# PReLU in the first layer of a three-stage kernel: two Relu parts on ScalarE, joined on VectorE, with three places for y

## The edit

The PReLU moves into the first layer.

Each quarter q of each step gets its PReLU before it is stored: ScalarE writes Relu(h) into one of four new tiles `pos` and Relu(-h) over `gt`; VectorE joins them as `pos - alpha * gt` in one instruction; the store goes from `pos`. The second layer's three PReLU instructions per tile go. To make room, y has three places instead of four and no buffer for T2: T2 is made over B22, B21 is loaded where B12/T1 was, and B22 is loaded a second time, where T3 was. The split of B22 and T4 moves from the last pair of a block to the first pair of the next.

```diff
-        yb = [at(f"yb{q}", 98 + 4 * q, [2, TOK]) for q in range(4)]
-        t2_buf = at("t2_buf", 200, [2, TOK])
+        yb = [at(f"yb{i}", 102 + 4 * i, [2, TOK]) for i in range(3)]
+        pos = [at(f"pos{i}", (98, 200, 202, 204)[i], [TOK]) for i in range(POS)]
...
             def load_y(n, q):
...
+                    place = (0, 1, 1, 2)[q]
...
+                elif q == 2 and n < LAST:
+                    sp.wait_ge(yop_lo[T1], n + 1)
+                    sp.wait_ge(t2_made, n + 1)
...
+            def load_b22(n):
+                sp.wait_ge(yop_lo[T3], n + 1)
+                sp.dma_start(yb[0][:, :, :], y_dram[2 * n + 1][:, 2:4, :]).then_inc(yb_loaded[0], 16)
...
-            def store_g(n, i, q, made):
-                sp.wait_ge(made, s + 1 if q == 0 else A_STEPS + s + 1)
-                sp.dma_start(dst[:, q, :], gt[i % 2][:, q, 0:width(n)]).then_inc(gt_stored[i % 2][q], 16)
+            def store_g(n, i, q):
+                k = result(n, i - i % 2, i, q)
+                sp.wait_ge(g_made, k + 1)
+                sp.dma_start(dst[:, q, :], pos[k % POS][:, 0:width(n)]).then_inc(g_stored[k % POS], 16)
...
+                    for q in (0, 3, 1, 2):
                         for i in (pair, pair + 1):
+                            store_g(n, i, q)
+                        if 0 < n < LAST and pair == 2 and q != 2:
+                            load_y(n + 1, {0: 0, 3: 1, 1: 3}[q] if n + 1 < LAST else {0: 0, 3: 2, 1: 1}[q])
+                        if n == 0 and pair == 4 and q != 2:
+                            load_y(1, {0: 0, 3: 1, 1: 3}[q])
+                        if n < LAST - 1 and pair == 6 and q == 0:
+                            load_y(n + 1, 2)
+                        if n < LAST - 1 and pair == 6 and q == 3:
+                            load_b22(n + 1)
...
             def keep_p1(n, i):
...
-                    act.wait_ge(gt_stored[i % 2][2], 16 * (s // 2))
+                    act.wait_ge(g_made, 8 * (s // 2) - 1 + i % 2)
...
+            def parts(n, i, q):
+                s = STEPS * n + i
+                k = result(n, i - i % 2, i, q)
+                one = gt[i % 2][:, q, 0:width(n)]
+                if q == 0:
+                    act.wait_ge(prod_done[3], A_STEPS + s + 1)
+                    if s >= 2:
+                        act.wait_ge(g_made, 8 * (s // 2 - 1) + i % 2 + 1)
+                    src = bank[BANKS_XYZ[i % 2][0]][:, 0:width(n)]
+                else:
+                    act.wait_ge((None, c12_ready, c21_ready, c22_ready)[q], A_STEPS + s + 1)
+                    src = one
+                if k >= POS:
+                    act.wait_ge(g_stored[k % POS], 16 * (k // POS))
+                nc.scalar.activation(pos[k % POS][:, 0:width(n)], src, ACT.Relu)
+                last = nc.scalar.activation(one, src, ACT.Relu, scale=-1.0)
+                last.then_inc(c11_ready if q == 0 else parts_ready, 1)
...
+# ScalarE, one pair: parts q=2 of the pair before; keep_p1 a, b; (first pair: B22, T4 of this block);
+# (hand-over: B11, T2, T1); parts q=0; (hand-over: B21); parts q=3; (hand-over: T3); parts q=1
...
+            def prelu(n, i, q):
+                k = result(n, i - i % 2, i, q)
+                f = i if q < 2 else i + STEPS
...
+                one = pos[k % POS][:, 0:width(n)]
+                nc.vector.scalar_tensor_tensor(out=one, in0=tile(n, i, q), scalar=minus_alpha[:, f:f + 1], in1=one,
+                                               op0=ALU.mult, op1=ALU.add).then_inc(g_made, 1)
...
                     c22(n, a)
                     c22(n, b)
+                    prelu(n, a, 0)
+                    prelu(n, b, 0)
+                    if hand_over:
+                        operand_lo(n + 1, B21)
                     c12(n, a)
                     c12(n, b)
+                    prelu(n, a, 3)
+                    prelu(n, b, 3)
                     if hand_over:
                         operand_lo(n + 1, T3)
-                        operand_lo(n + 1, B22)
                     c21(n, a)
                     c21(n, b)
-                    if hand_over:
-                        operand_lo(n + 1, T4)
+                    prelu(n, a, 1)
+                    prelu(n, b, 1)
+                    prelu(n, a, 2)
+                    prelu(n, b, 2)
```

More of the change, by code:

```diff
@@ L55, in attention_bilinear_prelu @@
     G_SLOTS, O_SLOTS = 4, 5
+    POS = 4
     PREP_EARLY = 3
@@ L160, in attention_bilinear_prelu @@
         yop_half = [at(f"yop_half{j}", op_at[j], [2, 2, HALF], F32R) for j in range(OPS)]
-        yb = [at(f"yb{q}", 98 + 4 * q, [2, TOK]) for q in range(4)]
-        t2_buf = at("t2_buf", 200, [2, TOK])
-        w_raw = [at(f"w_raw{i}", 98 + 12 * i, [2, TOK]) for i in range(2)]
-        w_sum = at("w_sum", 102, [4, 2 * P])
+        yb = [at(f"yb{i}", 102 + 4 * i, [2, TOK]) for i in range(3)]
+        w_raw = [at(f"w_raw{i}", 102 + 8 * i, [2, TOK]) for i in range(2)]
+        w_sum = at("w_sum", 106, [4, 2 * P])
+        pos = [at(f"pos{i}", (98, 200, 202, 204)[i], [TOK]) for i in range(POS)]
         gt = [at(f"gt{i}", 184 + 8 * i, [4, TOK]) for i in range(2)]
@@ L170, in attention_bilinear_prelu @@
         wo2 = [at(f"wo2_{i}", wo2_at[i], [2, 2, TOK], F32R) for i in range(STEPS)]
-        g_raw = [at(f"g_raw{i}", 98 + 4 * i, [2, TOK]) for i in range(G_SLOTS)]
+        g_raw = [at(f"g_raw{i}", (102, 106, 110, 200)[i], [2, TOK]) for i in range(G_SLOTS)]
         g_hl_at = [144 + 8 * i for i in range(O_SLOTS)]
         g_hl = [at(f"g_hl{i}", g_hl_at[i], [2, 2, TOK], F32R) for i in range(O_SLOTS)]
-        neg = at("neg", 200, [2, TOK])
         o_sb = [at(f"o_sb{i}", 184 + 8 * i, [TS, TOK]) for i in range(2)]
@@ L188, in attention_bilinear_prelu @@
         alpha_sb = at("alpha_sb", 206.5, [FB])
+        minus_alpha = at("minus_alpha", 206.5625, [FB])
         row_max = [at(f"row_max{i}", 206.625 + 0.125 * i, [CH]) for i in range(2)]
@@ L251, in attention_bilinear_prelu @@
         y_stored = [sem(f"y_stored{i}") for i in range(2)]
-        yb_loaded = [sem(f"yb_loaded{q}") for q in range(4)]
+        yb_loaded = [sem(f"yb_loaded{i}") for i in range(3)]
         t1_made = sem("t1_made")
@@ L270, in attention_bilinear_prelu @@
         c22_ready = sem("c22_ready")
-        gt_stored = [[sem(f"gt{i}_stored{q}") for q in range(4)] for i in range(2)]
+        parts_ready = sem("parts_ready")
+        g_made = sem("g_made")
+        g_stored = [sem(f"g_stored{i}") for i in range(POS)]
+        alpha_negated = sem("alpha_negated")
         wo_loaded = [sem(f"wo_loaded{i}") for i in range(OPS)]
@@ L275, in attention_bilinear_prelu @@
         g_loaded = [sem(f"g_loaded{i}") for i in range(G_SLOTS)]
-        neg_ready = sem("neg_ready")
-        g_ready = sem("g_ready")
         g_hi_ready = sem("g_hi_ready")
@@ L322, in operand, with loads, result @@
         def operand(n, j):
+            place = {B11: 0, T2: 2, T1: 1, B21: 1, T3: 0, B22: 2 if n == 0 else 0, T4: 1}[j]
             if n < LAST:
[L324 to L330, removed]
+                return yop[j], yb[place][:, :, :]
+            place, side = {B11: (0, 0), T2: (1, 0), T1: (0, HALF), B21: (2, 0), T3: (0, 0), B22: (2, HALF), T4: (2, 0)}[j]
+            return yop_half[j], yb[place][:, :, side:side + HALF]
+        def loads(place, n, again=False):
+            if place == 0:
+                return 1 if n == 0 else 2 * n + (1 if again else 0)
+            if place == 1:
+                return 2 * n + 1 + (1 if again else 0)
+            return n + 1
+        RESULTS = [(i, q) for q in (0, 3, 1, 2) for i in range(2)]
+        def result(n, pair, i, q):
+            return 2 * 4 * (4 * n + pair // 2) + RESULTS.index((i - pair, q))
         def weight_parts(i):
@@ L411, in load_y @@
             def load_y(n, q):
+                if n == LAST:
+                    if q in (1, 3):
+                        return
+                    place = q
+                else:
+                    place = (0, 1, 1, 2)[q]
                 if n == 0:
@@ L415, in load_y @@
                     sp.wait_ge(w3o_lo_ready, FA)
-                else:
-                    sp.wait_ge(yop_lo[T4], n)
-                    sp.wait_ge(t2_made, n)
+                    if q == 2:
+                        sp.wait_ge(yop_lo[T1], 1)
+                        sp.wait_ge(t2_made, 1)
+                elif q == 2 and n < LAST:
+                    sp.wait_ge(yop_lo[T1], n + 1)
+                    sp.wait_ge(t2_made, n + 1)
+                elif place == 0:
+                    sp.wait_ge(yop_lo[B22], n)
+                    sp.wait_ge(yop_lo[T3], n)
+                elif place == 1:
+                    sp.wait_ge(yop_lo[T4], n)
+                else:
+                    sp.wait_ge(yop_lo[T2], n)
+                    sp.wait_ge(t3_made, n)
+                    sp.wait_ge(t4_made, n)
                 if n == 1:
@@ L421, in load_y @@
                 t, h = q % 2, q // 2
-                if n < LAST or t == 0:
-                    sp.wait_ge(y_stored[t], 16 * (n + 1))
```

(148 more changed lines are left out.)

## What the kernel has to compute

```python
# attention in chunks of 64 gives x; then, with 4608 tokens, d_model 512:
a = x @ w1; b = x @ w2            # d_ff 1024
y = ((a * b) @ w3) @ w_out        # (phase A)
h = y @ w_in                      # (phase B, first layer) d_ff 2048
g = np.maximum(h, 0.0) + alpha * np.minimum(h, 0.0)   # PReLU, one alpha per column of h
out = g @ w_out2                  # (phase B, second layer)
```

## Where the time went without the edit

| | |
|---|---|
| median of 3 runs | 1457.28 us (1451.95 to 1457.63) |
| the profiled execution's own time | 1456.42 us |
| its span | 1454.6 us |
| TensorE matmul busy | 1404.4 us (97%) |
| VectorE busy | 797.4 us (55%) |
| ScalarE busy | 432.1 us (30%) |
| GpSimd busy | 267.0 us (18%) |
| granted TensorE clock, mean | 0.99 |

### One profiled run, no edit

How to read it: one execution, slowest core, us unless ns; L and a number is a source line. 1 busy time by engine, 2 the same in 40 slices (tenths; PEclk the granted TensorE clock), 3 DMA queues, 4 the chain that set the end, 5 groups by cost and what they waited for, 6 DMA issues and landing times.

```text
span 1454.6 us, 21399 instructions
## 1 busy us (share of the span) xinstructions
PE 1404.4 (97%) x8592; PEld 1166.6 (80%) x8592; DVE 797.4 (55%) x1124; ACT 432.1 (30%) x711; POOL 267.0 (18%) x208
## 2 busy tenths in 40 slices
PE   7889999999999999999999999999799999999998
PEld 5668878788788888888887888888788888888887
DVE  5877765865745523444236353535396566566550
ACT  4754422423321233434323131312122222222221
POOL 2233321312312100144452111101700000000000
PEclk9999999999999999999999999999999999999999
DMA  7564755555445646454353424233653333333330
GB/s 275 190 227 187 247 175 194 190 182 189 153 160 171 238 152 204 156 179 147 116 171 134 167 109 165 105 136 138 225 160 130 130 127 98 123 128 119 131 101 29
DMA packets 96419, 231.05 MB, mean 159 GB/s; under 512 B 9920, under 2 KB 16064, under 8 KB 92608
## 3 DMA queue, kind: packets, MB, share of 16 engines
q1 hardware_dynamic: 87536, 181.45, 37.0%
q10 hardware_dynamic: 8784, 48.24, 9.4%
HBM read 144.71 MB, written 84.93 MB: 158 GB/s over the span
## 4 chain that ended last, share of the span: by engine, by line
PE 83%; DVE 4%; DMA 3%; issue 1%; POOL 1%; SPq 1%; ACT 1%; ACTq 0%; DVEq 0%; POOLq 0%
PE bank L702 27%; PE bank L706 26%; PE bank L703 26%; DMA ab_dram<-ga_w 2%; DVE xop L1282 1%; DMA g_half<-gt 1%; PE bank L745 1%; PE bank L731 1%; PE bank L720 1%; DMA yb<-y_dram 0%; DVE ga_u L1414 0%; DVE row_max L1297 0%; DVE ga_u L1419 0%; DVE row_sum L1306 0%; DVE ga_w L1404 0%
## 5 line engine op out<-in xcount | busy, mean ns | idle before, releaser
L1506 DVE TENSOR_TENSOR gt<-bank,gt 128x512 f32<-128x512 f32 (+1 forms) x200 | 124.6, 636 | 205.3 <-PE bank L706 163.4
L702 PE MATMUL bank<-wo,g_hl 128*128 128x512 f32 x576 | 224.1, 389 | 0.0
L703 PE MATMUL bank<-wo,g_hl 128*128 128x512 f32 x576 | 224.1, 389 | 0.0
L706 PE MATMUL bank<-wo,g_hl 128*128 128x512 f32 x576 | 224.1, 389 | 0.0
L702 PE MATMUL bank<-yop,wop 128*128 128x512 f32 x448 | 174.4, 389 | 1.2 <-DVE gt L1506 1.2
L706 PE MATMUL bank<-yop,wop 128*128 128x512 f32 x448 | 174.3, 389 | 0.0
L703 PE MATMUL bank<-yop,wop 128*128 128x512 f32 x448 | 174.3, 389 | 0.0
L1282 DVE TENSOR_TENSOR g_hl<-g_raw,g_hl 128x1024 fp32r<-128x1024 f32 x72 | 88.2, 1225 | 135.5 <-ACT g_hl L1224 135.5
L1224 ACT CAST g_hl<-g_raw 128x1024 fp32r<-128x1024 f32 x72 | 75.5, 1049 | 266.6 <-PE bank L706 245.4
L702 PEld LDWEIGHTS bank<-wo,g_hl 128*128 128x128 f32 x576 | 108.1, 188 | 22.6
L706 PEld LDWEIGHTS bank<-wo,g_hl 128*128 128x128 f32 x576 | 108.1, 188 | 22.5
(11 more groups left out here) (144 smaller groups left out, 2438.7 us busy)
## 6 DMA issues: line engine op xcount, KB each, us to landing
g_dram<-gt SPq DMA_DIRECT2D x128, 256.0 KB, 2.4
g_raw<-g_dram SPq DMA_DIRECT2D x64, 512.0 KB, 4.2
wab_ring<-wab_dram ACTq DMA_DIRECT2D x16, 1792.0 KB, 8.7
qk<-qkv SPq DMA_DIRECT2D x36, 512.0 KB, 5.2
ab_raw<-ab_dram SPq DMA_DIRECT2D x72, 256.0 KB, 2.8
vh<-qkv SPq DMA_DIRECT2D x36, 256.0 KB, 4.1
y_dram<-y_out ACTq DMA_DIRECT2D x9, 1024.0 KB, 4.0
yb<-y_dram SPq DMA_DIRECT2D x18, 512.0 KB, 6.0
```

The lines of the kernel that those rows point to most:

```text
L702: nc.tensor.matmul(dst, stat(HI), mov(HI), start=first, stop=False, skip_group_check=onto)
L703: nc.tensor.matmul(dst, stat(LO), mov(HI), start=False, stop=False, skip_group_check=onto)
L706: return nc.tensor.matmul(dst, stat(HI), mov(LO), start=False, stop=last, skip_group_check=onto)
L1506: return nc.vector.tensor_tensor(tile(n, i, dst), bank[BANKS_XYZ[i % 2][k]][:, 0:width(n)], tile(n, i, src), ALU.add)
```

## Timing with the edit

The kernel now needs 2.6% more time.

The changed kernel takes 1493.68 us (median of 4 runs, 1491.14 to 1494.94) against 1456.65 us before (median of 4, with one run more than the three above): a ratio of 1.0259, interval 1.0232 to 1.0285. It is 37 us slower. Its profiled execution took 1494.94 us with a span of 1493.1 us.

What follows compares the result with a forecast made beforehand. TensorE was taken to bound the kernel where the change acts: 1457.3 us, less 1.2 us of full-block waits, plus 17 us of waits at three hand-overs, gave 1473 us, range 1457 to 1483.

Steps and rivals of the forecast that it cites:

- the sum, 1457.3 - 1.2 + 17: Whole kernel: 1457.3 us before, less 1.2 us of full-block waits, plus 17 us of hand-over waits, near 1473 us.
- At most about 10 us can be won, and the second layer is off the path: First layer: TensorE waits only 1.2 us and 8.6 us there; second layer: TensorE is full, so removing work gains nothing.
- TensorE waits 5 to 7 us at three hand-overs, 15 to 21 us in all: Hand-overs: C21 done 27 to 28.5 us after the last pair's start, needed at 21.6; waits 15 to 21 us in all.
- The 1.2 us in the first block go: Full blocks of the first layer: TensorE's 1.2 us of waits on VectorE were expected to disappear.
- The 8.6 us in the half block stay roughly: Half block: TensorE's 8.6 us of waits on ScalarE stay, its Relus waiting for four places, each used twice per pair.
- The way to the other side: Hand-overs: B21's load lands well before VectorE needs it, all 9.8 us of waits go, about 1448 us; chance 0.12.

## Afterwards

### Why the prediction named the right place and came out too low

The forecast was 1473 us, 1457 to 1483; measured were 1493.68 us. The direction and the place were right, and the range was too low.

Main cause. The first layer works in four full blocks of tokens and a half one; between two blocks, at a hand-over, the operands of the next are split. At three of the four hand-overs TensorE waits 9.0, 7.4 and 6.4 us (22.8 us) for VectorE's C21, the addition that frees the PSUM bank of the next block's product 1. In the order of VectorE's instructions the split of operand B21 stands in front of C12 and C21, and it needs a load that goes out only after the last pair's C11 has been joined (VectorE's `pos - alpha * gt`) and stored. With that split moved behind C21, on VectorE and ScalarE, and nothing else, the kernel took 1467.42 us: 26.3 of the 37.0 us came back. With the join left out it took 1454.43 us, with both 1445.42 us. The joins are thus the other half of the cause: they hold the load back, lengthen the chain behind it, and cost about 22 us (1467.42 - 1445.42) even where the order is right, 17 of them in the half block (59.6 against 42.6 us).

The step that failed is the sum, 1457.3 - 1.2 + 17. It took the idle time at the three hand-overs for the only cost and put two other terms at nothing without a reason. It gave the full blocks 15.8 us more; they took 36.0 us more. The 20.2 us between are 6.7 us of low clock (put at nothing), 5.8 us more in the three long waits, 5.1 us of other small waits (put at nothing), and 2.6 us that no row places. The half block, put at no change, took 3.3 us more.

Step by step:

- "At most about 10 us can be won, and the second layer is off the path." Right: the second layer took 396.1 us before and 396.6 after, though its PReLU is gone. With the joins left out and the split behind C21 the kernel came to 1445.42 us, some 10 us under the 1455.88 us of the kernel before in the same set of runs.
- "TensorE waits 5 to 7 us at three hand-overs, 15 to 21 us in all." The right waits by the right chain, sized too low: 17 us went into the sum, 22.8 were measured. At the second hand-over C21 was done 29.2 us behind the start of the last pair, where 27 to 28.5 were forecast. The load went out 0.8 us after the joins, behind two stores that the forecast had left out. A join was put at 0.6 us from the neighbouring addition; it takes 0.70 to 0.75 us with GpSimd idle, and the two behind the load took 2.53 us together, beside GpSimd's sum for T4. The split of B21 went the other way: put at 1.3, against a mean of 1.5 in the row that was named for it, it took 1.23. The first wait is the longest, 9.0 us: there C22 itself came late, behind the splits of T2 and T1, so that the two joins in front of the load ended 5.4 us after TensorE had finished product 4, against 2.1 at the second hand-over. What made it late was not tested.
- Missing altogether: the clock. Behind each of the three waits TensorE ran at a granted clock of 0.50 for 4 to 5 us, which costs about 6.7 us. The sum counted idle time only. With the load issued earlier the last two waits fell to 1.6 and 1.7 us and the clock stayed at 1.00 behind them.
- "The 1.2 us in the first block go." Wrong: six small waits stand there instead (0.2 to 1.5 us, 4.7 us in all), in a stretch in which GpSimd prepares the last weights and then T1 and T2 beside the joins. With the join left out one wait is left, 1.5 us.
- "The 8.6 us in the half block stay roughly." Near in size, 9.9 us, but the block took 3.3 us more; the clock was at 0.50 for 9.3 us behind its waits instead of 6.2. The prediction laid these waits to the four places alone. Part of them is GpSimd beside the joins: with its subtraction replaced by a write the waits fell to 5.7 us, and with no joins to 0.4 us.
- The way to the other side, a load that lands well before VectorE needs it: it did not. At the second hand-over the load went out at 867.28 us and landed at 872.1, and VectorE stood idle for 6.78 us.

The sum of the full blocks, 36.0 us: 26.7 us more of waits (27.9 instead of 1.2), about 6.7 us of low clock, and 2.6 us that no row places; restarts behind small waits, whose first matmul takes 0.50 instead of 0.39 us, may be part of it, which was not tested.

### What to carry to other kernels

When work is added to an engine with 45% idle time, count it where its queue is in order: what stands in front of the instruction that frees a PSUM bank, and what each of these waits for. A load whose place comes free late belongs behind everything that TensorE waits for, or has to be issued as soon as its place is free, and not behind stores that wait for new work: here the first alone was worth some 26 us and the second alone some 16. For a wait of TensorE of the size seen here, 6.4 us and more, add the slow stretch behind it to the sum.

### What the runs showed of the hardware

In these traces a join on VectorE (`pos - alpha * gt`, which reads two tiles of SBUF) and a GpSimd instruction that reads SBUF hold each other up. VectorE's timeline of the changed kernel has one join of 0.75 and one of 2.66 us; GpSimd's stands below it:

```profile
923.05 0.75 DVE L1612 SCALAR_TENSOR_TENSOR pos<-gt,minus_alpha,pos 128x512 f32<-128x512 f32 x1 [2.52 <-ACT gt L1268]
924.09 2.66 DVE L1612 SCALAR_TENSOR_TENSOR pos<-gt,minus_alpha,pos 128x512 f32<-128x512 f32 x1 [0.29 <-ACT gt L1268]
```

```profile
923.80 2.40 POOL L681 TENSOR_TENSOR yb<-yb,yb 128x1024 f32<-128x1024 f32 x1 [46.86 <-DMA yb<-y_dram]
926.34 2.67 POOL L688 TENSOR_TENSOR yb<-yb,yb 128x1024 f32<-128x1024 f32 x1
```

The long join begins 0.3 us into GpSimd's instruction and ends 0.55 us after its end at 926.20, about the length of a join. GpSimd's next instruction, which begins 0.4 us before the end of that join, takes 2.67 us instead of 2.40. VectorE's additions of one PSUM and one SBUF tile were the same in both kernels, 690 and 687 ns. The Trainium skill, page "SBUF — State Buffer", section "Who interferes with whom", says that a VectorE instruction with two SBUF inputs contends with a GpSimd instruction that reads SBUF, and not with one that only writes it. These traces agree: with GpSimd's subtraction turned into a write, the half-width joins took 495 ns in the mean instead of 795, and those that ran beside the write alone took 472 to 487.

The granted clock after a wait: in the changed kernel TensorE ran at 0.50 for 4.1 to 5.1 us behind idle stretches of 6.4 to 9.0 us, and with the load issued earlier at 1.00 behind waits of 1.6 and 1.7 us. In between it went either way. In the half block of the changed kernel waits of 3.04 and 3.53 us were followed by 6.2 and 3.2 us at 0.50, and one of 3.35 us by none; with the join left out and the load held, the clock fell 0.9 us after a wait of 1.83 us, and stayed at 1.00 behind one of 2.92.
